# Logits and the turning of x in 64x64 blocks of the array, with shared banks

## The chip, the cores and the metric

One core of a Trainium2 chip. The metric is the device time of one execution in microseconds, the median of several runs. A run of this kernel took 392.13 to 396.33 us.

## The reference

Three parts follow each other on 4608 tokens (8 batches of 576) of width 512 (8 heads of 64).

```
ret = (q @ k^T / 8) * D            # D[i,j] = gamma_h^(i-j) for i >= j, else 0, per batch and head
x   = ret @ v, heads side by side  # 4608 x 512
logits = x @ phi                   # 4608 x 32 slots
slot_input = softmax over tokens(logits)^T @ x           # 32 x 512
slot_out   = per expert (8, 4 slots each): relu(slot_input @ w1) @ w2
y   = softmax over slots(logits) @ slot_out              # 4608 x 512
out = ((y @ u1) * (y @ u2)) @ w3 @ w_out
```

All of it is in float32. Both softmaxes use the same logits: one is taken over the tokens, for which the maximum of each slot is needed, one over the 32 slots of a token.

## The kernel before

**Stages.** The tokens are 36 tiles of 128, in four groups of nine. A loop over the tiles makes x, the logits and the first softmax's sums (to about 166 us). Then come the experts (to about 245 us), mixed with the folding of w3 with w_out, and at last products over features of the second softmax, in nine chunks of 512 tokens.

**The tile loop.** Attention with decay is computed in a chunked form with a running state, so each tile costs TensorE the same. A tile's q, k and v come as one load of 1 MB into one of four places (`SLOTS_IN`, L444); POOL scales v in place (L561), which frees TensorE to start its scores. A load is issued when the tile four before it is through (`out_ready`). TensorE's program is written by hand as `step(i, r)` with four steps unrolled in a loop of nine passes (L777). In step n it does, in this order:
- scores and update of tile n+1 (`next_scores`, L648 and L661), each sixteen products in 64x64 blocks of the array;
- in three steps of the whole loop a `dispatch` of a finished group (L727, L732), under an If; the code of three dispatches is part of the body;
- logits of tile n-2 (L711), with columns of 32: slots on the rows of the result, tokens along it, in bank 7 (`RAW`);
- the products with the state (L676), phase 0 of those with the scores (L693), the turning of x of tile n-1 (L705: four 128x128 transposes into bank 6, `X_NAT`), and phase 1 (L693 again).

x is made transposed in PSUM; DVE scales it into one of two buffers `x_t` (L1249), from which logits and turning read.

**The other engines.** DVE in each step: the masking of the next scores (L1207), two states (L1230), one part of the softmaxes of the last group, and the scaling of x. ACT copies the logits (L1016) and the turned x (L1007, into a ring of twelve tiles `x_nat`), and puts exponentials, small copies of maxima and the splitting of fold weights in between. ACT's order in step n is logits of n-2, then x of n-1. After a group's last tile, DVE takes the maximum over tokens from the logits as they are (L1257), ACT the exponential (L1040), DVE turns it into token rows in blocks of 32 (L1272), and TensorE's dispatch multiplies it with x. For the second softmax DVE turns the raw logits (L1279) and works on token rows (L1285 to L1305).

**Waits around the change.** TensorE takes a credit `logits_copied` ahead of phase 0, two of which are given at the start, so that a copy may be late by a step; the copies of x have no wait of their own on TensorE, being ahead of those of logits in ACT's order. Semaphores may be counted down by the products themselves (`then_inc(..., -1)`), since the loop's waits are on constants.

Of the kernel before, what the change touches and what calls it, by code (L numbers as in the profile page):

```python
# [80 lines left out]
def build(nc, pkg, consts, phi, units, fold_w, out, c_rows):  # L81
    ctx = ExitStack()
    with ctx:
# [39 lines left out]
        logits_raw = place("logits_raw", [P, 2, TILES * SLOTS])  # L123
# [101 lines left out]
        OUT_T, UPDATE, X_NAT, RAW = 2, 4, 6, 7  # L225
        STATE, LOGITS, MISC = 4, 6, 7

# [20 lines left out]
        x_nat_ready = sem("x_nat_ready")  # L248
        logits_ready = sem("logits_ready")
# [6 lines left out]
        exp_ready = sem("exp_ready")  # L256
        raw_turned = sem("raw_turned")
        exp_nat_ready = sem("exp_nat_ready")
        sums_ready = sem("sums_ready")
        sums_copied = sem("sums_copied")  # L260
# [177 lines left out]
        def _(sp):  # L438
# [50 lines left out]
            for u in range(6, UNITS):  # L489
# [3 lines left out]
                if u == 9:  # L493

                    sp.wait_ge(x_turned, NTILES)
# [143 lines left out]
        def _(pe):  # L639
# [44 lines left out]
            def through_scores(r, phase):  # L684

                for a in range(PAIRS):
                    for half in range(2):
# [8 lines left out]
                        if a >= PAIRS - 2:  # L696
                            last.then_inc(phase_done if phase == 0 else out_ready, 1)
                        elif phase == 1:
                            last.then_inc(phase_done, -1)
                        elif half == 0:  # L700
                            last.then_inc(x_t_ready if a == 0 else logits_copied, -1)

            def turn_x(r):
                for a in range(PAIRS):
                    last = nc.tensor.transpose(psum[:, X_NAT, P * a:P * (a + 1)], x_t[:, r % 2, a, :], ident)  # L705
                last.then_inc(x_turned, 1)

            def logits(r):
                for a in range(PAIRS):
                    for j in range(SUBS):  # L710
                        last = mm(psum[SLOTS * j:SLOTS * (j + 1), RAW, 0:SLOTS], phi_sb[:, a, :],  # L711
                                  x_t[:, r % 2, a, SLOTS * j:SLOTS * (j + 1)],
                                  start=(a == 0), stop=(a == PAIRS - 1))
                        if a == PAIRS - 1:
                            last.then_inc(logits_ready, 1)

            def dispatch(g):

                pe.wait_ge(exp_nat_ready, g + 1)
                pe.wait_ge(x_nat_ready, NTILES if g == GROUPS - 1 else dispatched_at(g) - 1)  # L720
# [20 lines left out]
            def step(i, r):  # L741
# [4 lines left out]
                else:  # L746
                    with pe.If(i < NTILES // SLOTS_IN - 1):
                        next_scores(after)
                for g in range(GROUPS - 1):
# [3 lines left out]
                if r > 1:  # L753
                    logits(two_before)
                else:
                    with pe.If(i > 0):
                        logits(two_before)

                pe.wait_ge(x_t_ready, 1)
                through_states(r)  # L760
                pe.wait_ge(logits_copied, 1)
                through_scores(r, 0)
                if r > 0:
                    turn_x(before)
                else:
                    with pe.If(i > 0):
                        turn_x(before)
# [86 lines left out]

            logits(SLOTS_IN - 2)
# [3 lines left out]
            logits(SLOTS_IN - 1)  # L859
            turn_x(SLOTS_IN - 1)  # L860
            fold(5)
# [20 lines left out]
            pe.wait_ge(x_nat_ready, NTILES)  # L882
# [119 lines left out]
        def _(act):  # L1002
            copy = nc.scalar.copy

            def copy_x(n):
                act.wait_ge(x_turned, n + 1)
                copy(x_nat[:, n % NAT_RING, :], psum[:, X_NAT, :]).then_inc(x_nat_ready, 1)  # L1007

            def copy_logits(n):
                g, t = divmod(n, TILES)  # L1010
                act.wait_ge(logits_ready, SUBS * (n + 1))
                if g >= 2 and t == 0:

                    act.wait_ge(raw_turned, g - 1)
                    act.wait_ge(exp_ready, g - 1)
                copy(logits_raw[:, g % 2, SLOTS * t:SLOTS * (t + 1)], psum[:, RAW, 0:SLOTS]  # L1016
                     ).then_inc(group_copied if n == NTILES - 1 else logits_copied, 1)
                if t == TILES - 1 and n < NTILES - 1:
# [15 lines left out]
            def exp_logits(g):  # L1034
# [5 lines left out]
                nc.scalar.activation(exp_t[:, :], logits_raw[:, g % 2, :], ACT.Exp,  # L1040
# [536 lines left out]
```

## Time and profile before

| | us |
|---|---|
| median of three runs | 393.22 (392.13, 393.22, 396.33) |
| the profiled execution's own time | 394.4 |
| its span | 392.6 |
| TensorE busy, products | 358.9 |
| TensorE busy, weight loads | 278.2 |
| DVE / ACT / POOL busy | 167.5 / 125.2 / 161.9 |
| mean granted TensorE clock | 0.969 |

Times inside are from the start of the span. TensorE's products overlap each other, so its busy time says when it had work and not how well it used it; the starts of successive groups of products say what one costs. A float32 product shows as two records of a weight load and two of a product; a transpose as one of each. "issue" as the reason of an idle stretch means that the profile shows nothing that the engine waited for.

### The profile page before, as it was taken

The numbers are of one execution on the slowest core, as the hardware profiler recorded it, in microseconds if no ns is written. First come the engines' busy times: TensorE is split into PE (matmuls) and PEld (weight loads), VectorE is DVE, ScalarE is ACT, GpSimd is POOL, SyncE is SP. The second block draws the span as 40 slices with busy tenths as digits, with TensorE's granted clock in tenths as the row PEclk, the third lists the DMA queues.
The fourth block names the chain that finished last, engine by engine and source line by source line (L and its number), as shares of the span: only waits on it lengthen the run. The fifth ranks groups of instructions, "written<-read, shape, count | busy, mean of one in ns | idle before, by whom it ended". The sixth has DMA issues, their size and how long they took to land. (4 is left out here: it accounts for less than half of the span.)

```text
span 392.6 us, 16090 instructions
## 1 busy us (share of the span) xinstructions
PE 358.9 (91%) x7123; PEld 278.2 (71%) x7123; DVE 167.5 (43%) x329; ACT 125.2 (32%) x275; POOL 161.9 (41%) x155
## 2 busy tenths in 40 slices
PE   2683987898999999999999999899999999999996
PEld 1573876777878887774656555468878888888885
DVE  1321454556757765573013000699853323233320
ACT  1000121321433342222324220532734444434442
POOL 2521222322443542133546451298954554554530
PEclk9856799999999999999999999999999999999999
DMA  7898499897887886879999996057226655556222
GB/s 262 351 387 341 149 398 426 337 374 250 312 308 240 313 310 231 314 294 411 427 425 427 425 428 273 0 92 237 76 88 228 230 189 188 190 179 235 114 107 107
DMA packets 25914, 104.77 MB, mean 267 GB/s; under 512 B 2660, under 2 KB 5284, under 8 KB 16164
## 3 DMA queue, kind: packets, MB, share of 16 engines
q1 hardware_dynamic: 25892, 104.47, 71.1%
q8 instruction: 14, 0.23, 0.2%
q14 instruction: 8, 0.07, 0.0%
HBM read 94.14 MB, written 10.32 MB: 266 GB/s over the span
## 5 line engine op out<-in xcount | busy, mean ns | idle before, releaser
L561 POOL TENSOR_TENSOR pkg_sb<-pkg_sb,const_sb 128x512 f32<-128x512 f32 x36 | 37.5, 1042 | 106.4 <-DMA pkg_sb<-in_tiles 106.4
L623 POOL TENSOR_TENSOR feat<-c_sb 128x512 f32<-128x512 f32 x45 | 56.9, 1275 | 46.2 <-PE psum L991 44.3
L991 PE MATMUL psum<-m_hi,feat_hi 128*128 128x512 f32 x144 | 56.1, 390 | 0.3 <-DVE m_lo L1480 0.3
L991 PE MATMUL psum<-m_lo,feat_hi 128*128 128x512 f32 x144 | 56.0, 389 | 0.0
L991 PE MATMUL psum<-m_hi,feat_lo 128*128 128x512 f32 x144 | 56.0, 389 | 0.0
L428 DVE TENSOR_TENSOR feat_lo<-feat,feat_hi 128x512 fp32r<-128x512 f32 x34 | 27.2, 801 | 62.2 <-ACT feat_hi L1149 61.0
L1249 DVE TENSOR_TENSOR x_t<-psum,x_decay 128x512 f32<-128x512 f32 x36 | 24.9, 691 | 40.9 <-PE psum L693 40.9
L1007 ACT COPY x_nat<-psum 128x512 f32<-128x512 f32 x36 | 21.1, 586 | 65.8 <-PE psum L705 65.8
L648 PE MATMUL psum<-pkg_sb 64*64 64x64 f32 x1152 | 26.9, 234 | 16.2 <-POOL pkg_sb L561 7.3
L693 PE MATMUL psum<-weights_t,pkg_sb 64*64 64x64 f32 x1152 | 35.3, 238 | 5.7 <-issue 5.5
L1149 ACT CAST feat_hi<-feat 128x512 fp32r<-128x512 f32 x45 | 27.9, 623 | 39.0 <-POOL feat L623 39.0
L588 POOL TENSOR_TENSOR w_lo<-fold_raw,w_hi 128x512 fp32r<-128x512 f32 x14 | 18.2, 1298 | 45.1 <-ACT wo_hi L1066 45.0
L648 PEld LDWEIGHTS psum<-pkg_sb 64*64 64x64 f32 x1152 | 23.4, 146 | 17.7 <-issue 17.5
L693 PEld LDWEIGHTS psum<-weights_t,pkg_sb 64*64 64x64 f32 x1152 | 26.2, 141 | 12.9 <-issue 12.6
L991 PEld LDWEIGHTS psum<-m_hi,feat_hi 128*128 128x128 f32 x144 | 27.0, 188 | 6.2 <-issue 0.7
L1207 DVE TENSOR_TENSOR weights_t<-psum,const_sb 128x512 f32<-128x512 f32 x36 | 24.7, 686 | 15.6 <-PE psum L648 14.9
L991 PEld LDWEIGHTS psum<-m_hi,feat_lo 128*128 128x128 f32 x144 | 27.0, 188 | 5.6
L991 PEld LDWEIGHTS psum<-m_lo,feat_hi 128*128 128x128 f32 x144 | 27.0, 188 | 5.6
L1230 DVE TENSOR_TENSOR state_sb<-psum,state_sb 128x256 f32<-128x256 f32 x56 | 23.5, 420 | 14.7 <-PE psum L676 12.4
L676 PE MATMUL psum<-pkg_sb,state_sb 64*64 64x64 f32 x1152 | 26.7, 234 | 2.1 <-issue 1.6
L1193 ACT COPY out_sb<-psum 128x512 f32<-128x512 f32 x36 | 21.2, 589 | 21.5 <-PE psum L991 19.5
L661 PE MATMUL psum<-pkg_sb 64*64 64x64 f32 x1152 | 27.3, 234 | 0.7 <-issue 0.7
(138 smaller groups left out, 569.0 us busy)
## 6 DMA issues: line engine op xcount, KB each, us to landing
pkg_sb<-in_tiles SPq DMA_DIRECT2D x34, 1024.0 KB, 4.9
unit_a<-in_units SPq DMA_DIRECT2D x16, 1024.0 KB, 13.8
c_sb<-c_rows SPq DMA_DIRECT2D x45, 256.0 KB
unit_x<-in_units SPq DMA_DIRECT2D x9, 1024.0 KB, 14.1
out<-out_sb SPq DMA_DIRECT2D x36, 256.0 KB, 2.0
fold_raw<-in_fold SPq DMA_DIRECT2D x6, 1024.0 KB, 9.3
unit_y<-in_units SPq DMA_DIRECT2D x5, 1024.0 KB, 12.3
unit_n<-in_units SPq DMA_DIRECT2D x4, 1024.0 KB, 12.2
```

The source lines that it names most:

```text
L428: engine.tensor_tensor(feat_lo[:, k, :], feat[:, k, :], feat_hi[:, k, :].bitcast(F32), ALU.subtract).then_inc(done, 1)
L561: nc.gpsimd.tensor_tensor(v_nat(n).rearrange("p (h d) -> p h d", h=HEADS), v_nat(n).rearrange("p (h d) -> p h d", h=HEADS), decay.unsqueez ...
L623: nc.gpsimd.tensor_tensor(feat[:, k, :], c_sb[:, s, x, :], c_sb[:, s, y, :], ALU.mult).then_inc(feat_ready, 1)
L648: last = mm(psum[cols, odd, HD * a:HD * (a + 1)], k_t(r)[rows, a, cols], q_t(r)[rows, a, cols], start=True, stop=True)
L661: last = mm(psum[HD * odd:HD * (odd + 1), UPDATE + half, HD * a:HD * (a + 1)], k_nat(r)[rows, cols], v_nat(r)[rows, cols], start=True, sto ...
L676: last = mm(out_of(a, odd, half), state_sb[rows, (2 * r + half) % STATES_IN, a, :], q_t(r)[rows, a, HD * half:HD * (half + 1)], start=(hal ...
L693: last = mm(out_of(a, odd, half), v_nat(r)[rows, HD * h:HD * (h + 1)], weights_t[rows, r % 2, odd, HD * a:HD * (a + 1)], start=False, stop ...
L991: last = mm(psum[:, OUT + b, :], x, y, start=(at == 0 and m == 0), stop=(at == 4 and m == 2))
L1149: copy(feat_hi[:, ORDER[at], :], feat[:, ORDER[at], :]).then_inc(feat_hi_ready, 1)
L1207: tt(weights_t[:, n % 2, :, :].rearrange("p k (a n) -> p k a n", a=PAIRS), psum[:, 0:2, 0:D // 2].rearrange("p k (a n) -> p k a n", a=PAIR ...
L1230: tt(to, new, state_sb[:, c % STATES_IN, :, :].rearrange("p a n -> p (a n)"), ALU.add).then_inc(done, 1)
L1249: tt(x_t[:, n % 2, :, :].rearrange("p (k b) n -> p k (b n)", k=2), psum[:, OUT_T:OUT_T + 2, 0:D // 2], x_decay[:, :, n0:n0 + P].rearrange( ...
```

## The change

Logits come out in token rows: for each of the four pairs of heads, each half of the 128 rows of x_t and each half of the tokens there is one product, with 64x64 values of x_t as weights and 64x32 of phi moving. The two halves of the rows go to two banks (6 and 7), 32 columns from column 256 on, and are two partial sums. The turning is done as sixteen products of 64x64 with the identity, into columns 0 to 255 of the same two banks. ACT copies both banks at once. DVE adds the partial logits, eight tiles and then one per group, and turns the sum for the first softmax; the second softmax has its token rows from the sum itself, so that `turn_raw` goes. What the diff leaves out are declarations, counts of `x_turned` (four a tile now) and the waits that follow from the new names.

As the two share banks, TensorE waits for the copy of x ahead of the logits (`x_copied`), and for the copy of the logits ahead of the turning (`logits_copied`, with one credit at the start). The dispatch goes behind the products with the state, waits for `dispatch_free`, and its copy gives the `logits_copied` for which the turning behind it waits. One fold part moves ahead of the last turning.

```diff
--- before.py
+++ after.py
...
@@ -697,27 +701,43 @@
                             last.then_inc(phase_done if phase == 0 else out_ready, 1)
                         elif phase == 1:
                             last.then_inc(phase_done, -1)
-                        elif half == 0:
-                            last.then_inc(x_t_ready if a == 0 else logits_copied, -1)
-
-            def turn_x(r):
+                        elif (a, half) == (0, 0):
+                            last.then_inc(x_t_ready, -1)
+
+            def turn_x(r, consumes=True):
                 for a in range(PAIRS):
-                    last = nc.tensor.transpose(psum[:, X_NAT, P * a:P * (a + 1)], x_t[:, r % 2, a, :], ident)
-                last.then_inc(x_turned, 1)
-
-            def logits(r):
+                    for odd in range(2):
+                        rows = slice(HD * odd, HD * (odd + 1))
+                        for half in range(2):
+                            cols = slice(HD * half, HD * (half + 1))
+                            last = mm(psum[cols, X_NAT + odd, HD * a:HD * (a + 1)], x_t[rows, r % 2, a, cols],
+                                      ident[rows, rows], start=True, stop=True)
+                            if (a, odd, half) == (0, 0, 0) and consumes:
+                                last.then_inc(logits_copied, -1)
+                            if a == PAIRS - 1:
+                                last.then_inc(x_turned, 1)
+
+            def logits(r, consumes=True):
                 for a in range(PAIRS):
-                    for j in range(SUBS):
-                        last = mm(psum[SLOTS * j:SLOTS * (j + 1), RAW, 0:SLOTS], phi_sb[:, a, :],
-                                  x_t[:, r % 2, a, SLOTS * j:SLOTS * (j + 1)],
-                                  start=(a == 0), stop=(a == PAIRS - 1))
-                        if a == PAIRS - 1:
-                            last.then_inc(logits_ready, 1)
+                    for odd in range(2):
+                        rows = slice(HD * odd, HD * (odd + 1))
+                        for half in range(2):
+                            cols = slice(HD * half, HD * (half + 1))
+                            last = mm(psum[cols, X_NAT + odd, LOGITS_AT:LOGITS_AT + SLOTS], x_t[rows, r % 2, a, cols],
+                                      phi_sb[rows, a, :], start=(a == 0), stop=(a == PAIRS - 1))
+                            if (a, odd, half) == (0, 0, 0) and consumes:
+                                last.then_inc(x_copied, -1)
+                            if a == PAIRS - 1:
+                                last.then_inc(logits_ready, 1)
 
             def dispatch(g):
 
                 pe.wait_ge(exp_nat_ready, g + 1)
-                pe.wait_ge(x_nat_ready, NTILES if g == GROUPS - 1 else dispatched_at(g) - 1)
+                if g == GROUPS - 1:
+                    pe.wait_ge(x_nat_ready, 1)
+                else:
+                    pe.wait_ge(dispatch_free, g + 1)
+
                 def nat(t):
                     return x_nat[:, (g * TILES + t) % NAT_RING, :]
 
@@ -746,24 +766,27 @@
                 else:
                     with pe.If(i < NTILES // SLOTS_IN - 1):
                         next_scores(after)
+                if r > 1:
+                    pe.wait_ge(x_copied, 1)
+                    logits(two_before)
+                else:
+                    with pe.If(i > 0):
+                        pe.wait_ge(x_copied, 1)
+                        logits(two_before)
+
+                pe.wait_ge(x_t_ready, 1)
+                through_states(r)
                 for g in range(GROUPS - 1):
                     if dispatched_at(g) % SLOTS_IN == r:
                         with pe.If(i == dispatched_at(g) // SLOTS_IN):
                             dispatch(g)
-                if r > 1:
-                    logits(two_before)
-                else:
-                    with pe.If(i > 0):
-                        logits(two_before)
-
-                pe.wait_ge(x_t_ready, 1)
-                through_states(r)
-                pe.wait_ge(logits_copied, 1)
                 through_scores(r, 0)
                 if r > 0:
+                    pe.wait_ge(logits_copied, 1)
                     turn_x(before)
                 else:
                     with pe.If(i > 0):
+                        pe.wait_ge(logits_copied, 1)
                         turn_x(before)
                 pe.wait_ge(phase_done, QUARTERS)
                 through_scores(r, 1)
@@ -852,13 +875,16 @@
                     if n is not None:
                         fold_part(n)
 
+            pe.wait_ge(x_copied, 1)
             logits(SLOTS_IN - 2)
             fold(1)
             pe.wait_ge(logits_copied, 1)
             pe.wait_ge(x_t_ready, 1)
-            logits(SLOTS_IN - 1)
+            logits(SLOTS_IN - 1, False)
+            fold(1)
+            pe.wait_ge(group_copied, 2 * GROUPS)
             turn_x(SLOTS_IN - 1)
-            fold(5)
+            fold(4)
 
             dispatch(GROUPS - 1)
             fold(4)
@@ -1003,19 +1029,22 @@
             copy = nc.scalar.copy
 
             def copy_x(n):
-                act.wait_ge(x_turned, n + 1)
-                copy(x_nat[:, n % NAT_RING, :], psum[:, X_NAT, :]).then_inc(x_nat_ready, 1)
+                act.wait_ge(x_turned, QUARTERS * (n + 1))
+                copy(x_nat[:, n % NAT_RING, :].rearrange("p (a k d) -> p k a d", a=PAIRS, k=2),
+                     psum[:, X_NAT:X_NAT + 2, 0:D // 2].rearrange("p k (a d) -> p k a d", a=PAIRS)
+                     ).then_inc(x_nat_ready if n == NTILES - 1 else x_copied, 1)
 
             def copy_logits(n):
                 g, t = divmod(n, TILES)
                 act.wait_ge(logits_ready, SUBS * (n + 1))
-                if g >= 2 and t == 0:
-
-                    act.wait_ge(raw_turned, g - 1)
-                    act.wait_ge(exp_ready, g - 1)
-                copy(logits_raw[:, g % 2, SLOTS * t:SLOTS * (t + 1)], psum[:, RAW, 0:SLOTS]
-                     ).then_inc(group_copied if n == NTILES - 1 else logits_copied, 1)
-                if t == TILES - 1 and n < NTILES - 1:
+                if g > 0 and t in (0, TILES - 1):
+
+                    act.wait_ge(parts_added, 2 * g - (1 if t == 0 else 0))
+                copy(logit_parts[:, :, SLOTS * t:SLOTS * (t + 1)], psum[:, X_NAT:X_NAT + 2, LOGITS_AT:LOGITS_AT + SLOTS]
+                     ).then_inc(group_copied if n == NTILES - 1 else
+                                dispatch_free if n + 2 in [dispatched_at(i) for i in range(GROUPS - 1)] else
+                                logits_copied, 1)
+                if t >= TILES - 2 and n < NTILES - 1:
 
                     copy(mark[:, :], const_sb[0:1, 0:1]).then_inc(group_copied, 1)
 
...
@@ -1047,7 +1076,7 @@
 
             def copy_sums(g):
                 act.wait_ge(sums_ready, SUBS * (g + 1))
-                copy(group_sum[:, g, :], psum[:, X_NAT, :]).then_inc(sums_copied, 1)
+                copy(group_sum[:, g, :], psum[:, X_NAT, :]).then_inc(logits_copied, 1)
 
             def split_hi(w):
 
@@ -1084,15 +1113,15 @@
                     nc.scalar.activation(hid[:, 512 * r:512 * (r + 1)], psum[:, 4 + r, :],
                                          ACT.Relu).then_inc(hid_ready, 1)
 
-            act.sem_inc(logits_copied, 2)
+            act.sem_inc(logits_copied, 1)
             for n in range(1, NTILES):
                 g, t = divmod(n, TILES)
-                if g > 0 and t == 7:
+                if g > 0 and t == 6:
                     exp_combine(g - 1)
+                if n > 1:
+                    copy_logits(n - 2)
                 if g > 0 and n == dispatched_at(g - 1):
                     copy_sums(g - 1)
-                if n > 1:
-                    copy_logits(n - 2)
                 copy_x(n - 1)
                 if g > 0 and t == 1:
                     move_parts(g - 1)
...
@@ -1249,12 +1278,25 @@
                 tt(x_t[:, n % 2, :, :].rearrange("p (k b) n -> p k (b n)", k=2), psum[:, OUT_T:OUT_T + 2, 0:D // 2],
                    x_decay[:, :, n0:n0 + P].rearrange("p (k b) n -> p k b n", k=2), ALU.mult).then_inc(x_t_ready, 1)
 
+            def add_parts(g, last):
+
+                lo, hi = (SLOTS * (TILES - 1), SLOTS * TILES) if last else (0, SLOTS * (TILES - 1))
+                nat = comb[:, :, :].rearrange("p t s -> p (t s)")[:, lo:hi]
+                dve.wait_ge(group_copied, 2 * g + 1 + last)
+                if g > 0 and not last:
+
+                    dve.wait_ge(c_ready, g)
+                    dve.wait_ge(exp_ready, g)
+                tt(nat, logit_parts[:, 0, lo:hi], logit_parts[:, 1, lo:hi], ALU.add).then_inc(parts_added, 1)
+                dve.wait_ge(parts_added, 2 * g + 1 + last)
+                nc.vector.transpose(logits_raw[:, lo:hi], nat).then_inc(raw_turned, 1)
+
             def max_parts(g):
 
-                dve.wait_ge(group_copied, g + 1)
+                dve.wait_ge(raw_turned, 2 * g + 2)
                 if g > 0:
                     dve.wait_ge(parts_moved, SUBS * g)
-                nc.vector.tensor_reduce(neg_part[:, :], logits_raw[:, g % 2, :], AX.X, ALU.max, negate=True).then_inc(part_max, 1)
+                nc.vector.tensor_reduce(neg_part[:, :], logits_raw[:, :], AX.X, ALU.max, negate=True).then_inc(part_max, 1)
 
             def max_slots(g):
 
...
@@ -1321,8 +1356,10 @@
 
                     dve.sem_inc(states_ready, 1)
                 if g > 0:
-                    for at, part in ((1, max_parts), (2, max_slots), (3, turn_exp), (4, turn_raw), (5, max_combine),
-                                     (6, shift_combine), (7, sum_combine), (8, divide_combine)):
+                    if t < 2:
+                        add_parts(g - 1, t)
+                    for at, part in ((1, max_parts), (2, max_slots), (3, turn_exp), (4, max_combine),
+                                     (5, shift_combine), (6, sum_combine), (8, divide_combine)):
                         if t == at:
                             part(g - 1)
                 scale_x(n)
@@ -1340,6 +1377,8 @@
                                           psum[:, LOGITS + r, :]).then_inc(hid_t_ready, 1)
 
             g = GROUPS - 1
+            add_parts(g, 0)
+            add_parts(g, 1)
             max_parts(g)
             dve.wait_ge(part_max, GROUPS)
             for j in range(SUBS):
...
```

## Rows read from the trace of the kernel before

**Rows 1.** Windows of TensorE: stretch, its length, busy (records), granted clock, DMA share, GB/s.

```profile
56.00:76.00 20.00, 14.53 (x689) 1.00 0.94 377
...
97.00:166.00 69.00, 67.87 (x3131) 1.00 0.81 286
170.00:245.00 75.00, 75.00 (x492) 1.00 0.96 402
```

**Rows 2.** Timeline of TensorE, one step: start, duration, engine, line, operation, records.

```profile
103.28 0.46 PE L693 MATMUL psum<-weights_t,pkg_sb 64*64 64x64 f32 x16
103.56 0.68 PE L648 MATMUL psum<-pkg_sb 64*64 64x64 f32 x32
104.03 0.68 PE L661 MATMUL psum<-pkg_sb 64*64 64x64 f32 x32
104.64 0.47 PE L711 MATMUL psum<-x_t,phi_sb 128*32 128x32 f32 x32
105.04 0.69 PE L676 MATMUL psum<-pkg_sb,state_sb 64*64 64x64 f32 x32
105.58 0.46 PE L693 MATMUL psum<-weights_t,pkg_sb 64*64 64x64 f32 x16
105.97 0.66 PE L705 MATMUL psum<-const_sb,x_t 128*128 128x128 f32 x4
106.56 0.46 PE L693 MATMUL psum<-weights_t,pkg_sb 64*64 64x64 f32 x16
```

**Rows 3.** Timeline of DVE, the scaling of x at five ends of steps.

```profile
42.31 0.69 DVE L1249 TENSOR_TENSOR x_t<-psum,x_decay 128x512 f32<-128x512 f32 x1 [2.11 <-PE psum L693]
...
56.51 0.69 DVE L1249 TENSOR_TENSOR x_t<-psum,x_decay 128x512 f32<-128x512 f32 x1 [1.08 <-PE psum L693]
...
75.76 0.69 DVE L1249 TENSOR_TENSOR x_t<-psum,x_decay 128x512 f32<-128x512 f32 x1 [1.11 <-PE psum L693]
...
103.94 0.69 DVE L1249 TENSOR_TENSOR x_t<-psum,x_decay 128x512 f32<-128x512 f32 x1 [1.16 <-PE psum L693]
...
165.49 0.69 DVE L1249 TENSOR_TENSOR x_t<-psum,x_decay 128x512 f32<-128x512 f32 x1 [1.89 <-PE psum L693]
```

**Rows 4.** Timeline of TensorE, the five waits for issue in the first pass.

```profile
16.93 0.58 PE L693 MATMUL psum<-weights_t,pkg_sb 64*64 64x64 f32 x10 [2.98 <-issue]
...
20.86 1.14 PE L676 MATMUL psum<-pkg_sb,state_sb 64*64 64x64 f32 x32 [1.63 <-issue]
...
26.30 0.58 PE L661 MATMUL psum<-pkg_sb 64*64 64x64 f32 x10 [0.72 <-issue]
...
32.94 0.34 PE L693 MATMUL psum<-weights_t,pkg_sb 64*64 64x64 f32 x8 [2.52 <-issue]
...
38.68 0.31 PE L711 MATMUL psum<-x_t,phi_sb 128*32 128x32 f32 x2 [3.39 <-issue]
```

**Rows 5.** Timeline of POOL, the scaling of the tile loaded at 103.94.

```profile
108.79 1.04 POOL L561 TENSOR_TENSOR pkg_sb<-pkg_sb,const_sb 128x512 f32<-128x512 f32 x1 [1.31 <-DMA pkg_sb<-in_tiles]
```

**Rows 6.** Timeline of ACT: copies of a dispatch's sums, of logits, of turned x.

```profile
82.40 0.59 ACT L1050 COPY group_sum<-psum 128x512 f32<-128x512 f32 x1 [2.96 <-PE psum L732]
...
105.25 0.19 ACT L1016 COPY logits_raw<-psum 128x32 f32<-128x32 f32 x1 [0.24 <-PE psum L711]
...
106.67 0.59 ACT L1007 COPY x_nat<-psum 128x512 f32<-128x512 f32 x1 [1.15 <-PE psum L705]
```

**Rows 7.** Groups by line of DVE, 40 to 170 us: busy, mean ns, idle before.

```profile
L1290 DVE TENSOR_TENSOR comb<-comb,comb_red 128x288 f32<-128x288 f32 x3 | 1.5, 514 | 0.0
```

**Rows 8.** The page's DMA queues: packets, MB, share of 16 engines.

```profile
q8 instruction: 14, 0.23, 0.2%
```

**Rows 9.** Windows of TensorE, first pass, columns as in rows 1.

```profile
17.00:30.00 13.00, 10.65 (x294) 0.50 0.88 337
30.00:34.00 4.00, 1.48 (x66) 0.93 1.00 416
34.00:44.00 10.00, 6.61 (x193) 0.50 0.49 168
```

More of the change, by code:

```diff
@@ L122, in build @@
         exp_nat = place("exp_nat", [P, TILES * SLOTS])
-        logits_raw = place("logits_raw", [P, 2, TILES * SLOTS])
+        logits_raw = place("logits_raw", [P, TILES * SLOTS])
+        logit_parts = place("logit_parts", [P, 2, TILES * SLOTS])
         comb = place("comb", [P, TILES, SLOTS])
@@ L224, in build @@
         psum = ctx.enter_context(nc.psum_tensor("psum", [P, 8, 512], F32))
-        OUT_T, UPDATE, X_NAT, RAW = 2, 4, 6, 7
+        OUT_T, UPDATE, X_NAT = 2, 4, 6
         STATE, LOGITS, MISC = 4, 6, 7
+        LOGITS_AT = D // 2
         const_loaded = sem("const_loaded")
@@ L248, in build @@
         x_nat_ready = sem("x_nat_ready")
+        x_copied = sem("x_copied")
+        dispatch_free = sem("dispatch_free")
         logits_ready = sem("logits_ready")
@@ L256, in build @@
         exp_ready = sem("exp_ready")
+        parts_added = sem("parts_added")
         raw_turned = sem("raw_turned")
@@ L259, in build @@
         sums_ready = sem("sums_ready")
-        sums_copied = sem("sums_copied")
         comb_max = sem("comb_max")
@@ L493, in _ @@
                 if u == 9:
-                    sp.wait_ge(x_turned, NTILES)
+                    sp.wait_ge(x_turned, QUARTERS * NTILES)
                 if u == 11:
@@ L881, in _ @@
             pe.wait_ge(slot_in_ready, 1)
-            pe.wait_ge(x_nat_ready, NTILES)
+            pe.wait_ge(x_nat_ready, 1)
             for u in range(32):
@@ L1039, in exp_logits @@
                     act.wait_ge(exp_nat_ready, g)
-                nc.scalar.activation(exp_t[:, :], logits_raw[:, g % 2, :], ACT.Exp,
+                nc.scalar.activation(exp_t[:, :], logits_raw[:, :], ACT.Exp,
                                      bias=neg_max[:, g:g + 1],
@@ L1237, in scale_x @@
                 if n >= 2:
-                    dve.wait_ge(x_turned, n - 1)
+                    dve.wait_ge(x_turned, QUARTERS * (n - 1))
                     dve.wait_ge(logits_ready, SUBS * (n - 1))
@@ L1272, in turn_exp @@
                 nc.vector.transpose(exp_nat[:, :], exp_t[:, :]).then_inc(exp_nat_ready, 1)
-            def turn_raw(g):
-                if g > 0:
-                    dve.wait_ge(c_ready, g)
-                nc.vector.transpose(comb[:, :, :].rearrange("p t s -> p (t s)"), logits_raw[:, g % 2, :]
-                                    ).then_inc(raw_turned, 1)
             def max_combine(g):
-                dve.wait_ge(raw_turned, g + 1)
+                dve.wait_ge(parts_added, 2 * g + 2)
                 nc.vector.tensor_reduce(comb_red[:, 0, 0:TILES], comb[:, :, :], AX.X, ALU.max).then_inc(comb_max, 1)
@@ L1289, in shift_combine @@
                 dve.wait_ge(comb_max, g + 1)
+                dve.wait_ge(raw_turned, 2 * g + 2)
                 tt(comb[:, :, :], comb[:, :, :], comb_red[:, 0, 0:TILES].unsqueeze(2).to_broadcast([P, TILES, SLOTS]),
@@ L1355, in _ @@
             dve.wait_ge(weight_ready, 1)
-            dve.wait_ge(sums_copied, GROUPS - 1)
             nc.vector.tensor_scalar(group_sum[:, 0, :], group_sum[:, 0, :], weight[:, 0:1], None,
@@ L1384, in _ @@
                inv_total[:, :].unsqueeze(1).to_broadcast([P, 4, SLOTS]), ALU.mult).then_inc(slot_in_ready, 1)
-            turn_raw(g)
             max_combine(g)
```

## The prediction

> **What bounds the kernel now.** I read the stretches first: from 97 us to 166 us TensorE is busy 67.87 of 69 us and in the expert stage after it 75.00 of 75, so both follow TensorE's order of work, and a microsecond gained or lost in the tile loop moves the end by about one [rows 1]. Then the order of one step. From one phase 1 to the next it is 3.28 us: phase 1 0.28, scores 0.47, update 0.61, logits 0.40, states 0.54, phase 0 0.39, turning 0.59 [rows 2]. The scale of x, which waits for the end of a step, gives the pace of whole passes (a pass is four steps): 42.31 to 165.49 is 123.2 us for eight passes, and the third pass (56.51 to 75.76) took 19.25 us because its loads came late [rows 3]. In that pass the DMA share is 0.94 [rows 1]. Last I looked at the first pass, where TensorE stood still five times for "issue", 0.72 to 3.39 us, with nothing that it waited for [rows 4].
>
> **What a step gains.** Sixteen 64x64 products issue in 0.47 us and eight in half of that; that is my price for the new turning too (0.59 before). The new logits load 64-column weights where 32 were loaded, so I take 0.47, between 0.24 (half the columns moved) and 0.61 (the update's own slot). A slot that is followed by another shape is longer: update 0.61 against 0.47, phase 0 0.39 against 0.24 [rows 2]. These changes of shape vanish. New sum: 0.24+0.47+0.47+0.47+0.50+0.24+0.47 = 2.86, 0.4 less than 3.28. [...]
>
> **What limits that gain.** Four tiles are held. A tile's place is free at 103.94 [rows 3], its successor is loaded and POOL has scaled it at 108.79 + 1.04, 5.89 us later [rows 5]; its scores stand two steps on. With 0.66 from phase 1 to the free place (103.28 to 103.94) and 0.28 from phase 1 to the scores [rows 2, 3], two steps last at least 0.66 + 5.89 + 0.05 - 0.28 = 6.3, so 3.16 a step.
>
> **New waits.** Logits wait for the copy of x: 0.70 us from the start of a turning to the copy, 0.59 for it [rows 2, 6], 1.3 in all against 1.65 of work between (turning, phase 1, scores, update): hidden, with 0.35 to spare; behind a late one stand states and the rest of the step. The turning waits for the logits' copy: 0.67 to its start (0.61 now), 0.19 to 0.25 for two banks instead of one [rows 6], 0.9 against 1.2: hidden, except behind a long ACT item. Dispatch moves behind the states and its result must now be copied before the turning: the copy is 0.59 [rows 6], with some 0.3 of latency and 0.24 of phase 0 beside it, +0.65, so such a step goes from 5.45 (3.28 plus 2.17) to 2.86 + 2.17 + 0.65 = 5.7, three times. DVE adds two halves per group, 0.51 by the subtraction of the same size [rows 7], and transposes in two pieces what it transposed in one; beside 2.2 us of work in a 3.2 us step this hides, and I keep 0.5 in all for late scales. At the tail the add and a short transpose lie on the way to the last exponential: +0.4 under fold products, less 0.1 for the turning; I count 0.2. SP's units hang on the same events and shift with them; POOL's items don't change.
>
> **What the change costs in code.** The turning goes from 4 records each of weights and products to 32 each, so 56 more instructions in each of four unrolled steps, and four waits: the loop's body grows from about 1,497 (728 records, twice, and 41 waits and branches that I count in the code) to 1,725. The page shows instructions arriving as 14 packets of 0.23 MB together, 16 KB each [rows 8]. The five stalls say how much one holds: between the third and the fourth stand 102 product records (10+32+32+16+4+8), 204 instructions, 48 of a dispatch that is jumped over and some five waits, 257; the next stretch gives the same [rows 4]. So 256 instructions are a page. Counting back from the first stall, 462 instructions in, two pages came before, and the loop begins in the first of them. The fifth stall ends 70 product records before the loop's end: the body ends in the seventh page, with about 113 instructions of it left. The 14 packets are then one copy of everything behind those two pages (the whole program is about 3,750 instructions): no page of the loop is fetched twice, so seven are kept, and the eighth, which is fetched ahead as each next page is, displaced none.
>
> With 228 more the body ends 115 instructions inside the eighth page, and entering that calls for the ninth. [...]
>
> **Price of a jump back.** From one page's arrival to the next it was 3.93, 5.44, 6.64 and 5.74 us, mean 5.4 [rows 4]. [...] Then the clock: after 2.98 us idle the granted clock was 0.50 from 17 to 30, full at 30 to 34, and after the idle stretches 30.4 to 32.9 and 35.3 to 38.7 it was 0.50 again until 44, 5.4 us after work began anew [rows 4, 9]. Half clock for 5.4 us costs 2.7. A pass is 4x2.86 + 4.5 + 2.7 = 18.6, with a dispatch 2.8 more, 21.4. Eight passes: 5x18.6 + 3x21.4 = 157.2, less 0.9 for the last step, which has no scores and update, is 156.3; the load-bound pass adds about 1.5 because its stall delays loads. Against 123.2 that is +34.6.
>
> **First pass.** It is paced by pages, and one more page falls before its end: 98 product records are left after the fifth stall instead of 70, and more than half a page came earlier; at the half clock a record takes twice the 14.7 ns of 0.47/32, say 27 to 29, and the 112 extra cost 3.1, less what turning and logits save, +1.8 (0 to 5, a full page time). Sum: 34.6 + 1.8 + 0.2 = +36.6. The profiled execution was 394.4, its span 392.6; 431.0. The median of the runs is 1.2 lower: **429**. With 3.0 idle and no lower clock passes are 14.4 and 17.2, which gives 402; with 6.6 idle, 447.
>
> **Rivals.**
> - *All of the loop fits* (0.36). For it: nothing shows a limit. Then 103.94 to 165.49 (61.55 us, 17 steps) becomes 15x3.16 + 2x5.7 = 58.8 less 0.5 in the last two steps, -3.2; the steps from 42.31 to 97, mostly load-bound, -0.8; +1.8 first pass, +0.2 tail, +0.5 DVE: -1.5, so 392.9 and in the median's terms **392**. If besides the first pass doesn't grow (-1.8) and loads keep up with 2.9 a step in those 15 (-3.9), 386. Not slower; it decides if the ninth page leaves the first one alone.
> - *Every page is fetched anew in each pass* (0.07): eight pages of 4.5 us are 36 against 15.4 a pass, +165, about 560.
> - *One page a pass* (0.57) is the forecast.
>
> **Numbers.** What this kernel's measurement can tell from no change is about 1%, 3.9 us. Of the case in which all fits, 0.19 is faster than that and 0.17 within it. Slower: 0.64. The likeliest case alone is 402 to 447. The range 387 to 448 leaves out the very slow case and the outer edges of the two others.
>
> **What would show it.** Right: more instruction packets than 15, a wait for "issue" of 3 us or more before the first scores of each pass, and a granted clock of 0.5 behind it. Wrong: 14 or 15 packets and none of these; then steps of about 3.16 us between dispatches, with TensorE waiting for POOL's scale. The prices of a step show in the slots: logits and turning 0.47 each, update 0.47; a wait of 0.65 for the sums' copy in three steps. If an ACT wait stands before the turning in ordinary steps, my hidden waits were wrong.

## The result

After the change the kernel takes **555.91 us** (median of four runs, 554.45 to 557.50) against 392.68 before on the same chip (392.01 to 396.33): ratio 1.413, interval 1.403 to 1.423. The forecast was 429 with a range of 387 to 448. The direction came true, the size did not: +163 us instead of +36.6. The mechanism that the prediction named, fetching code of the loop again, is the cause; how much of it is fetched was the error.

Of the profiled execution of the changed kernel (span 552.7 us), first the page: granted clock in 40 slices of 13.8 us, and the DMA queue that brings instructions, with packets, MB and share.

```profile
PEclk9985775967957778575597859999999999999999
...
q8 instruction: 87, 1.43, 1.2%
```

87 packets stand against 14 [rows 8]. The clock is down until the loop ends at about 321 us and full afterwards, except at the very start of what follows (0.72 in the mean from 43 to 321 us, 0.58 from 318 to 332, 1.00 from 332 on). Next the waits of TensorE: the line that waited, for what, us in total, times, longest.

```profile
PE psum L652 <- issue: 55.0, 16, 5.1
PE psum L697 <- issue: 45.8, 18, 5.1
PE psum L726 <- issue: 11.4, 9, 2.1
PE psum L665 <- issue: 10.3, 6, 3.6
PE psum L680 <- issue: 9.3, 7, 2.0
...
PE psum L713 <- issue: 3.4, 7, 0.8
```

Together 135 us of standing still in which the profile shows nothing that TensorE waited for; before there were five such waits worth mention [rows 4]. All lines of a step appear in the list, so the waits lie all over the loop and not only at its start. The timeline of TensorE across one jump back, from the end of one pass into the next:

```profile
116.69 0.63 PE L697 MATMUL psum<-weights_t,pkg_sb 64*64 64x64 f32 x13
121.04 1.12 PE L652 MATMUL psum<-pkg_sb 64*64 64x64 f32 x29 [3.72 <-issue]
127.02 0.37 PE L652 MATMUL psum<-pkg_sb 64*64 64x64 f32 x2 [4.86 <-issue]
...
135.01 0.32 PE L726 MATMUL psum<-phi_sb,x_t 64*64 64x32 f32 x8 [1.68 <-issue]
...
142.79 0.33 PE L680 MATMUL psum<-pkg_sb,state_sb 64*64 64x64 f32 x4 [1.18 <-issue]
...
146.53 0.63 PE L665 MATMUL psum<-pkg_sb 64*64 64x64 f32 x28 [1.54 <-issue]
```

3.72 us at the jump itself is what was forecast (3 or more). The wait of 4.86 behind it, after 29 records of work, and the later ones are what was not. The waits stand where pages end, as the pass before shows (TensorE, four of its waits):

```profile
89.22 0.37 PE L652 MATMUL psum<-pkg_sb 64*64 64x64 f32 x2 [4.03 <-issue]
...
93.32 0.81 PE L713 MATMUL psum<-const_sb,x_t 64*64 64x64 f32 x20 [0.42 <-issue]
...
97.47 0.32 PE L726 MATMUL psum<-phi_sb,x_t 64*64 64x32 f32 x8 [1.68 <-issue]
...
101.49 0.33 PE L697 MATMUL psum<-weights_t,pkg_sb 64*64 64x64 f32 x2 [2.06 <-issue]
```

These starts are 4.0 to 4.2 us apart. Between them lie some 125, 126 and 102 product records; with as many weight loads, the waits of the program and, in the third stretch, the 48 instructions of a dispatch that is jumped over, each stretch is one page of 256 instructions. The scaling of x shows the pace, here at two ends of a pass:

```profile
117.47 0.69 DVE L1278 TENSOR_TENSOR x_t<-psum,x_decay 128x512 f32<-128x512 f32 x1 [6.00 <-PE psum L697]
...
152.52 0.69 DVE L1278 TENSOR_TENSOR x_t<-psum,x_decay 128x512 f32<-128x512 f32 x1 [3.24 <-PE psum L697]
```

A pass lasts about 35 us; the eight behind the first take 277.1 us (43.46 to 320.57), 34.6 each, where they took 15.4 [rows 3]. Windows of a pass of the changed kernel (columns as in rows 1, with all engines' busy times): TensorE has work in 19 to 20 of 33 to 35 us, at a mean granted clock of 0.70 to 0.75.

```profile
152.00:187.00 35.00, 19.22 (x789) 17.86 (x779) 10.45 (x22) 4.55 (x13) 5.44 (x5) 0.70 0.36 124
187.00:220.00 33.00, 20.05 (x799) 17.20 (x792) 9.96 (x20) 6.91 (x22) 5.61 (x5) 0.75 0.39 132
```

DMA, busy 0.81 of its time before [rows 1] and 0.36 and 0.39 here, idles as well: tiles are asked for later. The two profiled spans differ by 160 us. Idle time for "issue" grew by 124 (135 less 11), TensorE's busy time by 43 (401.7 against 358.9), and its other waits shrank by about 6. The 43 are mostly work at the half clock behind such idle stretches: the granted clock was 0.50 from 126.5 to 131.7 us and 1.00 from 132.0 on.

### The profile page after: what moved, and what is told of

The parts are those of the page before. It is cut to its first block and busy times, and to the rows that moved or that the text cites. A ratio compares the mean times of both kernels' runs of the same rounds, so it can differ in the third digit from the quotient of the medians.

```text
span 552.7 us, 18167 instructions
## 1 busy us (share of the span) xinstructions
PE 401.7 (73%) x8131; PEld 323.2 (58%) x8131; DVE 171.8 (31%) x341; ACT 126.9 (23%) x279; POOL 161.7 (29%) x155
## 5 line engine op out<-in xcount | busy, mean ns | idle before, releaser
L652 PE MATMUL psum<-pkg_sb 64*64 64x64 f32 x1152 | 38.6, 274 | 63.5 <-issue 55.0
L697 PE MATMUL psum<-weights_t,pkg_sb 64*64 64x64 f32 x1152 | 48.7, 271 | 46.2 <-issue 45.8
L652 PEld LDWEIGHTS psum<-pkg_sb 64*64 64x64 f32 x1152 | 32.9, 182 | 66.3 <-issue 66.2
L697 PEld LDWEIGHTS psum<-weights_t,pkg_sb 64*64 64x64 f32 x1152 | 38.5, 178 | 51.1 <-issue 50.2
L680 PE MATMUL psum<-pkg_sb,state_sb 64*64 64x64 f32 x1152 | 38.2, 269 | 9.4 <-issue 9.3
L665 PE MATMUL psum<-pkg_sb 64*64 64x64 f32 x1152 | 37.3, 270 | 10.4 <-issue 10.3
L726 PE MATMUL psum<-phi_sb,x_t 64*64 64x32 f32 x1152 | 35.3, 254 | 11.8 <-issue 11.4
L1043 ACT COPY logit_parts<-psum 128x64 f32<-128x64 f32 x36 | 7.7, 213 | 156.7 <-PE psum L726 156.6
L726 PEld LDWEIGHTS psum<-phi_sb,x_t 64*64 64x64 f32 x1152 | 32.4, 180 | 13.7 <-issue 13.7
L680 PEld LDWEIGHTS psum<-pkg_sb,state_sb 64*64 64x64 f32 x1152 | 32.9, 179 | 10.8 <-issue 10.7
L665 PEld LDWEIGHTS psum<-pkg_sb 64*64 64x64 f32 x1152 | 32.7, 181 | 11.0 <-issue 11.0
L713 PE MATMUL psum<-const_sb,x_t 64*64 64x64 f32 x1152 | 35.7, 269 | 4.5 <-issue 3.4
```

The source lines that it names most:

```text
L652: last = mm(psum[cols, odd, HD * a:HD * (a + 1)], k_t(r)[rows, a, cols], q_t(r)[rows, a, cols], start=True, stop=True)
L665: last = mm(psum[HD * odd:HD * (odd + 1), UPDATE + half, HD * a:HD * (a + 1)], k_nat(r)[rows, cols], v_nat(r)[rows, cols], start=True, sto ...
L680: last = mm(out_of(a, odd, half), state_sb[rows, (2 * r + half) % STATES_IN, a, :], q_t(r)[rows, a, HD * half:HD * (half + 1)], start=(hal ...
L697: last = mm(out_of(a, odd, half), v_nat(r)[rows, HD * h:HD * (h + 1)], weights_t[rows, r % 2, odd, HD * a:HD * (a + 1)], start=False, stop ...
L713: last = mm(psum[cols, X_NAT + odd, HD * a:HD * (a + 1)], x_t[rows, r % 2, a, cols], ident[rows, rows], start=True, stop=True)
L726: last = mm(psum[cols, X_NAT + odd, LOGITS_AT:LOGITS_AT + SLOTS], x_t[rows, r % 2, a, cols], phi_sb[rows, a, :], start=(a == 0), stop=(a = ...
```

## The experiments

Three theories, made after the result. **A**: the body's code touches eight pages of 256 instructions and calls for a ninth, and then every page comes anew in each pass: 9 packets a pass, 14 + 1 for the longer program + 8x9 = 87, which is what the page shows. **B**: only the first page does (the forecast). **C**: the new waits, shared banks or products cost the time.

**The same work, moved in its pages.** The changed kernel, with 85 instructions of met waits ahead of the first scores and so ahead of the loop. The 170 waits of the source become 85 instructions: the profile counts 18,252 instead of 18,167.

```
+            for _ in range(170):
+                pe.wait_ge(const_loaded, 0)
             pe.wait_ge(first_loaded[0], 16)
...
             with pe.Fori(0, NTILES // SLOTS_IN) as i:
```

> The changed kernel with 85 instructions that do nothing (waits for a semaphore to reach 0) put ahead of TensorE's loop, so that the loop's body of 1,725 instructions begins some 13 to 25 instructions into a 256-instruction page and ends inside the seventh page after it: seven pages and the one fetched ahead are eight. Theory 1 (the body with the page fetched ahead needs nine pages and only eight are held): no page comes twice, 14 to 16 instruction packets instead of 87, clock full after 50 us, and the time falls from 556 to 386 to 395 us. Theory 2 (the new waits for ACT's copies or the 64x64 shapes make the steps slow): the padding changes nothing, about 556. Theory 3 (the code is longer than TensorE can hold wherever it stands): still 60 or more packets and over 500.

Measured: 391.26 us (389.35 to 392.64), ratio to before 0.996 (0.994 to 0.999), and

```profile
q8 instruction: 16, 0.26, 0.3%
```

The body now begins just behind a page's start and touches seven. With the loop's work unchanged the 163 us are gone: C falls.

**The old work, longer code.** The kernel before, with products in one of the four steps, put under a condition that never holds, so that they are jumped over in every pass: 57 of them (228 instructions, the change's own growth), 18 (72), and 30 (120).

```
                 if r == 1:
+                    with pe.If(i * i == 7):
+                        for _ in range(57):
+                            mm(psum[0:HD, 0, 0:HD], k_t(r)[0:HD, 0, 0:HD], q_t(r)[0:HD, 0, 0:HD], start=True, stop=True)
```

> The kernel before, with 57 products (228 instructions) in its loop body under a condition that never holds, so that they are jumped over in each pass; body 1,728 instructions, the length of the changed one. Nothing else is changed. Theory 1: about 87 instruction packets and some 550 us. Theory 2: 393 to 396, as nothing more is executed.

> The kernel before with 18 products (72 instructions) jumped over in the body, which then ends about 25 instructions ahead of the end of the seventh page. Theory 1: 14 or 15 packets and 392 to 397 us. A theory in which each instruction more costs its share of the 160 us: about 442.

> The same with 30 products (120 instructions), the body ending about 23 instructions behind the start of the eighth page. Theory 1: the ninth page is called for in each pass, about 87 packets and some 540 to 560 us, though it has only 48 instructions more than the kernel with 72. A theory by share: about 475. If each pass lost only its first page: about 430.

Measured: 551.92, 394.67 and 459.33 us, one run each, beside 392.82 (390.57 to 397.55) for the kernel before. Waits of TensorE with 228, the two largest, and the page's queue row with 228, with 72 and with 120:

```profile
PE psum L648 <- issue: 54.0, 18, 4.8
PE psum L693 <- issue: 28.5, 10, 5.3
```

```profile
q8 instruction: 87, 1.43, 1.1%
```

```profile
q8 instruction: 15, 0.25, 0.2%
```

```profile
q8 instruction: 42, 0.69, 0.6%
```

Code that never runs costs the old kernel 159 us, with the same 87 packets: the length of the body is enough. With 120 more, the body ends about 23 instructions inside the eighth page, and three of the eight passes behind the first are long (75.50 to 112.46, 143.37 to 179.00 and 197.18 to 230.32 between scalings of x, 33 to 37 us, the others 14.8 to 19.1). 42 is 15 + 3x9: a pass is either whole in memory or fetched whole. Why only three are long was not tested; the forecast for this run, all passes long, was wrong. No pass fetches one page alone: B falls.

**Not any padding.** The changed kernel with 50 instructions of met waits at the same place, so that the body begins some 12 instructions before a page ends and still touches eight.

> The changed kernel with 50 instructions (waits that are already met) before the loop, instead of the 85 of the aligned one. The body then starts some 12 instructions before the end of a page, and its last instruction still lies in the eighth page after it, counted with the first. If what decides is the number of pages from the first to the last that the body touches, with the one fetched ahead: 87 or 88 packets and 545 to 560 us, like the changed kernel itself. If waits put before the loop help by something else (a later start of the loop, another phase against the loads), about 391, as with 85.

Measured: 554.89 us (one run), and

```profile
q8 instruction: 88, 1.44, 1.1%
```

So what helped in the first experiment was not padding as such but the page in which the body starts. That it was not the delay is shown less well here, since the first product came at 7.37 us and not at 10.11; the padding that is jumped over, below, settles it: no delay (6.74), and 391 us.

**Price by the page or by the jump.** The kernel before with the 57 products jumped over in all four steps (the edit is given against the kernel with one).

```
-                if r == 1:
+                if True:
                     with pe.If(i * i == 7):
                         for _ in range(57):
```

> The kernel before with 57 products that are jumped over in each of the four unrolled steps (912 instructions more, about 2,410 in the body, which then touches ten pages instead of eight as in the kernel with 228 more). If pages go round in the order in which they came and every one is fetched anew, a pass costs its pages, 10 or 11 of them by about 3.85 us (34.6 us a pass over nine pages): 38.5 to 42.4 us a pass, so 30 to 62 us more than the 552 with 228 more, 582 to 615 us, and 95 to 105 packets. If a pass pays a fixed price for its jump back, whatever the number of pages: about 552 again. As before, the code that is jumped over never runs, and the result is the full one.

Measured: 635.42 us (one run). Its scalings of x go from 53.02 to 405.16 in eight passes, 44.0 us each, and

```profile
q8 instruction: 114, 1.87, 1.3%
```

A fixed price of the jump (552 us) is out. The time is above what I gave for a price by the page, too. I had miscounted: the body begins with about 60 instructions of its first page left (the 29 product records ahead of the 4.86 us wait above, as many loads, and waits), and its 2,421 instructions touch eleven pages from there, not ten. Twelve with the one ahead, eight times, are 96, and 18 for the program, which is longer by three to four pages, make 114. By page, lower clock and work included, a pass is 44.0/12 = 3.67 us here and 34.6/9 = 3.85 in the changed kernel.

**Control for the padding.** The kernel before with the 85 instructions, here directly ahead of the loop and behind the first scores.

> Control: the kernel before with the same 85 instructions of already met waits before its loop. It loses what the padding itself costs: 1.5 to 3.5 us, so 394 to 396.5 and 15 or 16 packets, if the loop's place in its pages brings the short body nothing. If instead the alignment itself quickens the loop, it comes out at or below the kernel before, and part of the aligned kernel's gain would not be the change's. With this control the change itself, apart from its code's length, is worth the difference to the aligned kernel's 391.3: 3 to 5 us.

Measured: 395.62 us (393.25 to 399.44), ratio 1.008 (1.003 to 1.012), first pass ended at 43.65 instead of 42.31 [rows 3]. The padding costs about 3 us (1 to 5 by the interval) and brings nothing by itself. Against this control the change is worth some 4 us (395.62 less 391.26, or 1.1% by the two ratios), with the reservation that the padding stands in another place.

**Padding that is jumped over.** The changed kernel, aligned by 17 products under an If that is never true, tested twice, ahead of the loop.

```
+            with pe.Fori(0, 2) as j:
+                with pe.If(j * j == 7):
+                    for _ in range(17):
+                        mm(...)
+                pe.wait_ge(const_loaded, 0)
             pe.wait_ge(first_loaded[0], 16)
...
             with pe.Fori(0, NTILES // SLOTS_IN) as i:
```

> The changed kernel with the loop moved to the start of a page by instructions that are jumped over instead of 85 executed waits. The same steps and about 15 to 16 packets as the aligned one. There TensorE's first products came at 10.11 us instead of 6.66; if the 85 waits cost that, this kernel is 1 to 3 us faster, 388 to 390.5, and its ratio to the kernel before is 0.988 to 0.995. If the first pass is paced by the arrival of pages in any case, the gain is nought and it stays at 391.

Measured: 391.19 us (388.42 to 393.33), ratio 0.995 (0.992 to 0.999). The packets are 16 again. TensorE began at 6.74 us instead of the 10.11 of the first experiment, but the first pass ended at 43.69 instead of 44.70, and the median is the same. It stands still later instead:

```profile
13.86 0.58 PE L680 MATMUL psum<-pkg_sb,state_sb 64*64 64x64 f32 x9 [1.03 <-issue]
...
20.21 0.69 PE L665 MATMUL psum<-pkg_sb 64*64 64x64 f32 x11 [2.20 <-issue]
```

Of the 3.4 us that were won at the start 1.0 is left at the end of the first pass and none in the median: the second account in the expectation.

**The new logits without the new turning.** Waits, banks and order of the change, but the turning as four 128x128 transposes, two a bank. The body has 1,501 instructions and needs no padding.

```
             def turn_x(r, consumes=True):
                 for a in range(PAIRS):
+                    at = P * (a % 2)
+                    last = nc.tensor.transpose(psum[:, X_NAT + a // 2, at:at + P], x_t[:, r % 2, a, :], ident)
-                    for odd in range(2):
...
```

> The new logits, both banks, all waits and the order of the change, but x is turned by four 128x128 transposes (two into each bank) instead of 32 products of 64x64. The loop's body has about 1,501 instructions instead of 1,725 and ends in the seventh page. If the code's length alone cost the 163 us: 14 to 16 packets, no wait for issue at the pass starts, 388 to 394 us. By the slots a step lasts about 0.2 longer than in the aligned kernel (3.2 instead of 3.0), and the first pass is some 2 to 3 us shorter, as nothing is put before the loop. If the new waits or the shared banks had cost the time beside the code, it would stay far above 400. If the aligned kernel's shorter step comes from the new turning alone, the steps stay at 3.28 and the time at 393 to 396.

> The kernel with the new logits alone once more, in more rounds, beside the one with the fold part moved: the ratio to the kernel before was 0.989 (0.983 to 0.996). If that gain is the first pass's (about 2 us sooner) and that of the steps after it (about 0.7 us), less 1 us of tail, it comes to 0.990 to 0.996. If 0.989 was luck of the draw, the interval will hold 1.

Measured: 389.41 us, ratio 0.989 (0.983 to 0.996), then in 12 runs 389.81 us, ratio 0.995 (0.991 to 0.999). 14 packets. One step of its timeline:

```profile
97.33 0.46 PE L697 MATMUL psum<-weights_t,pkg_sb 64*64 64x64 f32 x16
97.61 0.68 PE L652 MATMUL psum<-pkg_sb 64*64 64x64 f32 x32
98.08 0.68 PE L665 MATMUL psum<-pkg_sb 64*64 64x64 f32 x32
98.54 0.66 PE L721 MATMUL psum<-phi_sb,x_t 64*64 64x32 f32 x32
98.98 0.71 PE L680 MATMUL psum<-pkg_sb,state_sb 64*64 64x64 f32 x32
99.54 0.46 PE L697 MATMUL psum<-weights_t,pkg_sb 64*64 64x64 f32 x16
99.93 0.66 PE L710 MATMUL psum<-const_sb,x_t 128*128 128x128 f32 x4
100.52 0.46 PE L697 MATMUL psum<-weights_t,pkg_sb 64*64 64x64 f32 x16
```

3.19 us from phase 1 to phase 1, against 3.28 [rows 2]: the update's slot fell from 0.61 to 0.46, the logits' own rose from 0.40 to 0.44. From step 18 to the loop's end (61.04 us, 101.22 to 162.26) this kernel gains 0.5 on the one before (61.55), the aligned ones 2.8 and 2.9 (58.74, 58.68). So most of the gain of these steps is the turning's, and the turning is what lengthens the code. In the median it does not show: the kernel without it is as fast.

**A fold part ahead of the tail's wait,** in the kernel with the new logits alone.

```
+            fold(1)
             pe.wait_ge(x_copied, 1)
             logits(SLOTS_IN - 2)
...
             turn_x(SLOTS_IN - 1)
-            fold(4)
+            fold(3)
```

> The kernel with the new logits alone, and in the tail one fold part put ahead of the wait for the copy of x, one less behind the last turning. There TensorE stood 0.38 us ahead of the logits of the last but one tile, with nothing else to do. From the last scaling of x to the last dispatch it was 6.47 us; if that wait was on the path, 6.1 now and about 0.4 us less in all, which this measurement can hardly tell. If the exponential's own chain decides, the dispatch starts where it did. Time 388.5 to 390, beside the same kernel without this.

Measured: 391.87 us, ratio 0.997 (0.994 to 1.001), beside 389.81 without the move: no gain, and above the 388.5 to 390 expected. From the last scaling to the dispatch it was 6.91 us instead of 6.47, and the dispatch now waits for the exponential:

```profile
168.97 1.92 PE L742 MATMUL psum<-x_nat,exp_nat 128*32 128x512 f32 x16 [0.72 <-DVE exp_nat L1309]
```

**The version to keep** beats both kernels only narrowly: the new logits alone (389.4 and 389.8) or the whole change with its loop aligned (391.2), each 0.4 to 1.1% below the kernel before. Their intervals don't tell them apart; the first needs no care about where the loop begins.

## Why the prediction was wrong

**One page a pass** failed. The forecast had the ninth page displace the first, to which the loop jumps back, and a pass then fetch that one page and pay for one stop. That the ninth displaces the first was my estimate; no row and no run shows which page goes. In the place of one stop a pass the runs showed every page come again: 87 and 88 packets, nine a pass, where the body touches eight pages, against 14 to 16 where it touches seven. The edge at the eighth page (72 instructions more end ahead of it and leave 15 packets, 228 end inside it and make 87), the call for the ninth (nine packets a pass where the body touches eight) and the stop at the jump back (3.67 to 5.10 us) were right; 42 and 114 packets fit the same count, but only after the runs, where I had expected 87 and 95 to 105. What I did not follow further: the first page, when it comes again, may itself displace another page of the loop. If pages go round in the order in which they came, it displaces the second, the second the third, and so on through the pass. The packets (9 a pass for eight pages, 12 for eleven, never one) fit this, and would fit as well if the page that was used longest ago went; I have not seen the places themselves. The mechanism stood among the rivals at 0.07, with eight pages of 4.5 us, +165 and 560 us; measured +163, from nine pages of 3.85. That its +165 comes so near is partly luck, as fewer pages at a higher price make up for one another. Its chance was the mistake: nothing in the profile spoke against it, and it only follows to the end what the forecast breaks off after the first page.

**Price of a jump back.** The idle time at the eight jumps was 3.67 to 5.10 us, 4.3 in the mean (4.5 taken): right. The 4.5 was my estimate, below the 5.4 from one page to the next [rows 4]; no run shows when the fetch at a jump starts. A half clock stood behind it as forecast: at the jump at 117 us the granted clock was 0.50 from 121 to 126 and from 126.5 to 131.7, and a slot of 32 records takes 0.82 to 0.91 between 127 and 130 us, against 0.47 [rows 2]. What failed is that this price was paid once a pass. Against the kernel before, a pass had not 4.5 + 2.7 but about 15 us more idle time (124 over eight) and some 5 of longer work (43 over eight, most of it at the half clock). Two slips of the sum change nothing in this: 431.0 less 1.2 is 429.8, and with 3.0 idle and no lower clock the sum as shown gives 396, not 402.

**A step** was to take 2.86 by slots, at least 3.16 by the ring of loads. The aligned kernel (85 waits), TensorE from phase 1 to phase 1:

```profile
98.23 0.43 PE L697 MATMUL psum<-weights_t,pkg_sb 64*64 64x64 f32 x16
98.47 0.68 PE L652 MATMUL psum<-pkg_sb 64*64 64x64 f32 x30
...
99.47 0.61 PE L726 MATMUL psum<-phi_sb,x_t 64*64 64x32 f32 x29
...
99.92 0.69 PE L680 MATMUL psum<-pkg_sb,state_sb 64*64 64x64 f32 x31
100.45 0.46 PE L697 MATMUL psum<-weights_t,pkg_sb 64*64 64x64 f32 x16
100.73 0.65 PE L713 MATMUL psum<-const_sb,x_t 64*64 64x64 f32 x32
101.20 0.43 PE L697 MATMUL psum<-weights_t,pkg_sb 64*64 64x64 f32 x16
101.82 0.69 PE L652 MATMUL psum<-pkg_sb 64*64 64x64 f32 x32 [0.20 <-POOL pkg_sb L565]
```

2.97 us, logits 0.45 and turning 0.47 as priced; then a wait for POOL's scale, the ring that I named; with such waits a step between 102.28 and 160.96 (jumped padding) took 3.12 in the mean (58.68 less two steps with a dispatch, 5.82 and 6.00, over 15). That includes the last steps, which have less to do; with the 0.5 that the prediction gave them it is 3.16, its bound. These 17 steps were put at 58.3 and took 58.7 both ways of aligning.

**Hidden waits.** None for the copies of x or of logits in ordinary steps: right. **Dispatch**: 0.65 of wait and a step of 5.7; the wait was 0.5 (1.4 us together, three times) and the steps 5.8 and 6.0 (111.68 to 117.50 and 142.72 to 148.72 with jumped padding): right. The 0.3 of latency in the 0.65 was my estimate.

**Tail**, +0.2: wrong, it was +1.5. From the last scaling to the dispatch it took 5.46 us before (165.49 to 170.95) and 6.94 in the aligned kernels (161.10 to 168.04 with the 85 waits); TensorE in the kernel before and in that one:

```profile
170.95 1.92 PE L727 MATMUL psum<-x_nat,exp_nat 128*32 128x512 f32 x16
```

```profile
168.04 1.92 PE L747 MATMUL psum<-x_nat,exp_nat 128*32 128x512 f32 x16
```

I had checked the wait for the copy of x where scores and update cover it; in the last two steps there are none:

```profile
158.53 0.67 PE L726 MATMUL psum<-phi_sb,x_t 64*64 64x32 f32 x32 [0.62 <-ACT x_nat L1038]
...
161.35 0.67 PE L726 MATMUL psum<-phi_sb,x_t 64*64 64x32 f32 x32 [0.62 <-ACT x_nat L1038]
```

(Jumped padding, TensorE.) The second stands in the tail; filling it with a fold part in the kernel with the logits alone gave nothing back, as DVE's turning of the exponential is next. With the logits alone the stretch is 6.47 us, so 1.0 of the 1.5 us comes without the new turning and 0.5 with it. How the 1.0 divides between the add, the transposes and the wait is open.

**First pass**, +1.8: +1.4 with jumped padding (43.69) and +1.2 in the changed kernel (43.46 against 42.31), of 0 to 5 given. **All of the loop fits**, 392: the aligned kernels, which make it fit, took 391.2.

## What to carry over

Before unrolling or splitting products into more instructions in a loop, count the pages of 256 instructions from the loop's first to its last. Here the loop ran free over seven and paid for every page, 3.7 to 3.9 us each with the lower clock included, once it ended well inside the eighth, even where the added code never ran. The packets of the instruction queue tell it at a glance: about as many as the program has pages (14 to 16 here), or that and nine more in every pass over eight pages (87), twelve over eleven (114). And a miss must be followed until it ends, not priced once: one page too many brought nine packets a pass.

## What was not expected of the hardware

- The edge isn't sharp: about 23 instructions inside the eighth page, three passes of eight were fetched whole (42 packets, 459 us), the others not at all. 93 us of difference to 552 hang on which passes are.
- Starting 3.4 us earlier (6.74 against 10.11) won 1.0 us at the first pass's end and nothing in the median. The 85 instructions that only wait for what is long met took more than those 3.4 us, as part of them ran while the first load was still on its way: 50 of them put the first product at 7.37 only. In the control, where they stand behind the first scores, the second scores began at 17.68 instead of 10.12 us, 7.6 later, an estimate of up to 90 ns for each; a page's arrival may be part of it.
